# Ranks along the partitions, a one-pass row list, and two re-ordered products around the routing of a mixture of experts

**Profile.** The page is one execution under the profiler, slowest core; times in us unless marked ns, Lnnn a source line. Parts: engine busy times, 40 slices in busy tenths (PEclk is TensorE's granted clock), DMA queues, the critical chain, the costliest instruction groups (busy, mean ns, idle before and its releaser), DMA issues.

```text
span 734.8 us, 11144 instructions
## 1 busy us (share of the span) xinstructions
PE 666.5 (91%) x4092; PEld 555.1 (76%) x4092; DVE 380.4 (52%) x626; ACT 330.9 (45%) x598; POOL 231.5 (32%) x305
## 2 busy tenths in 40 slices
PE   4899999999999994599999999999999999948986
PEld 2676777667676762599999999999999999734334
DVE  4676676858677784743534344444435352114222
ACT  5675767666675773112534443433444252112002
POOL 8856446281725000051050505041321505210000
PEclk9999999999999998559999999999999999977998
DMA  8910220303020000037190918264462959759994
GB/s 205 380 23 24 64 72 16 87 1 87 23 65 31 13 22 23 0 79 259 33 290 0 295 29 246 77 201 123 156 166 107 267 218 284 252 184 400 381 371 175
DMA packets 71299, 105.24 MB, mean 143 GB/s; under 512 B 31000, under 2 KB 39192, under 8 KB 70864
## 3 DMA queue, kind: packets, MB, share of 16 engines
q1 hardware_dynamic: 62496, 86.17, 34.8%
q0 software_dynamic: 8752, 18.38, 10.5%
HBM read 87.54 MB, written 16.99 MB: 142 GB/s over the span
## 4 chain that ended last, share of the span: by engine, by line
PE 51%; DMA 3%; DVE 1%; SPq 1%; issue 1%; ACT 0%; DVEq 0%; POOLq 0%; ACTq 0%
PE psum_c L899 12%; PE psum_c L901 12%; PE psum_c L900 12%; DMA w_plain<-in_moe_w 2%; PE psum_d L1260 2%; PE psum_c L921 2%; PE psum_c L894 1%; PE psum_c L945 1%; PE psum_d L1208 1%; PE psum_c L933 1%; PE psum_c L935 1%; PE psum_c L934 1%; SPq L1187 1%; DMA x<-y_sums 1%; DMA y_sums<-y_rows,give 1%
## 5 line engine op out<-in xcount | busy, mean ns | idle before, releaser
L877 POOL DMA_INDIRECT y_sums<-y_rows,give x32 | 52.0, 1625 | 203.9 <-ACT y_rows L982 189.1
L450 DVE TENSOR_REDUCE row_max<-psum_a 128x1 f32<-128x768 f32 x96 | 91.6, 955 | 42.9 <-PE psum_a L549 42.5
L362 ACT ACTIVATE probs<-psum_a,row_max 128x768 f32<-128x768 f32 x96 | 86.6, 902 | 35.9 <-DVE row_max L450 34.8
L899 PE MATMUL psum_c<-x_hi,w_parts 128*128 128x416 f32 x256 | 91.4, 357 | 0.9 <-DVE x_lo L1025 0.7
L901 PE MATMUL psum_c<-x_lo,w_parts 128*128 128x416 f32 x256 | 90.5, 353 | 0.0
L900 PE MATMUL psum_c<-x_hi,w_parts 128*128 128x416 f32 x256 | 90.3, 353 | 0.0
L1041 DVE SCALAR_TENSOR_TENSOR h_lo<-psum_c,h_hi 128x416 fp32r<-128x416 f32 x64 | 37.8, 591 | 95.9 <-ACT h_hi L992 95.9
L1517 DVE TENSOR_TENSOR w_parts<-w_plain,w_parts 128x2048 fp32r<-128x2048 f32 x30 | 68.6, 2290 | 32.6 <-ACT w_parts L1495 32.6
L559 PE MATMUL psum_a<-ident,probs 128*128 128x128 f32 x576 | 81.2, 274 | 2.7 <-DVE p_t L454 2.3
L992 ACT ACTIVATE h_hi<-psum_c 128x416 fp32r<-128x416 f32 x64 | 33.2, 518 | 104.0 <-PE psum_c L901 104.0
L899 PE MATMUL psum_c<-h_hi,w_parts 128*128 128x416 f32 x224 | 79.9, 357 | 0.0
(11 more groups left out here) (234 smaller groups left out, 1066.4 us busy)
## 6 DMA issues: line engine op xcount, KB each, us to landing
w_plain<-in_moe_w SPq DMA_DIRECT2D x34, 1024.0 KB, 12.4
w_plain<-in_moe_w SPq DMA_DIRECT2D x12, 2048.0 KB, 13.2
soft_extra<-in_moe_w SPq DMA_DIRECT2D x2, 2048.0 KB, 23.9
y_sums<-zeros POOLq DMA_DIRECT2D x13, 256.0 KB, 10.1
early_room<-in_q SPq DMA_DIRECT2D x16, 192.0 KB, 4.1
early_room<-in_k SPq DMA_DIRECT2D x16, 192.0 KB, 4.0
early_room<-in_v SPq DMA_DIRECT2D x16, 192.0 KB, 2.5
x_rows<-x_all SPq DMA_DIRECT2D x8, 384.0 KB, 3.5
```

Of the source, the lines that this page charges most:

```text
L362: nc.scalar.activation(probs[step % RING][:, :, :], sc[step % 2], ACT.Exp, bias=row_max[:, step % 4:step % 4 + 1], accum_out=den[:, step % ...
L450: nc.vector.tensor_reduce(row_max[:, step % 4:step % 4 + 1], sc[step % 2], AX.XY, ALU.max, negate=True).then_inc(max_done, 1)
L877: nc.gpsimd.indirect_dma_start(out=dram["y"], out_offset=bass.IndirectOffsetOnAxis(ap=give[:, t:t + 1], axis=0), in_=y_rows[:, t, :], in_o ...
L899: nc.tensor.matmul(out, hi, a_hi, start=first, stop=False)
```

**Timings so far.**

- time, median of 3 runs: 739.46 us (736.71 to 739.62)
- the profiled execution: 736.52 us, span 734.8 us
- TensorE busy (matmul): 666.5 us, 91% of the span
- VectorE, ScalarE, GpSimd busy: 380.4, 330.9, 231.5 us
- mean granted TensorE clock: 0.958

**Reference program.**

```python
# attention: B, H, S, D = 2, 8, 768, 64
scores = np.where(mask, scale * q @ k.T, -1e9)
attn = exp(scores - max) / sum
x = (attn @ v) as rows of tokens                    # 1536 x 512

# mixture: E = 8 experts, F = 1024
logits = x @ w_gate
noisy_logits = logits + np.log1p(np.exp(x @ w_noise)) * noise
top2 = np.argpartition(-noisy_logits, 2, axis=1)[:, :2]
top2_w = softmax of the two chosen noisy logits
for e in range(E):
    for k in range(2):
        mask = top2[:, k] == e
        h = np.maximum(x[mask] @ w1[e], 0.0)
        out[mask] += top2_w[mask, k, None] * (h @ w2[e])

# then the soft mixture on out (phi, w1, w2), untouched here
```

**Modification.**

- The last group's product with V goes to another PSUM bank and is split into three tiles of 128 columns, issued at steps 94, 96 and 98; the groups' transposes back move to the bank that came free.
- Ranks: the sum of the chosen tokens over the 12 tiles is taken first (`picked`); two products with it give the totals and the counts of the partitions before (`above`). The running sum along the tiles stays on VectorE, and its result is added to `above` and the offsets in one row (`base`), with one more operation. The copies of ranks and totals out of PSUM go.
- The one-hot matrices of the row list are fp32r; the weights' product reads `left` as fp32 again.
- The gate values (`tot`, `value`) are computed after the list's matrices.
- In the experts stage the 24 weight products are placed around the transposes: 12, tile 0, 4, tile 1, 4, tiles 2 and 3, and the last 4; VectorE forms x_lo before it copies the weights.

```diff
@@ -148,6 +148,7 @@
     ASSIGN_AT = {5: (0, 1), 6: (2, 3), 7: (4,)}
     ROWS_AT = {8: 0, 10: 1}
     PV_AT = {2: (0, 1, 2), 5: (3, 4, 5)}
+    LAST_PV_AT = [STEPS - 2 + 2 * tile for tile in range(HALF)]
     N_SLOT, N_ACT, N_CUT = 8, 7, 4
 
     def slots_at(step):
@@ -203,10 +204,16 @@
         psum = ctx.enter_context(nc.psum_tensor("psum_a", [P, 8, 512], F32))
         sc = [psum[:, 0:2, 0:HALF * P], psum[:, 2:4, 0:HALF * P]]
         pt_a, pt_b = psum[:, 4, 0:HALF * P], psum[:, 5, 0:HALF * P]
-        pv = psum[:, 6, 0:HALF * P]
         prep = psum[:, 7, :]
-        back = prep[:, 0:HALF * P]
-        gate_ps = prep[:, HALF * P:HALF * P + GS * GE].rearrange("p (x e) -> p x e", e=GE)
+        GROUPS = 2 * s.UNITS
+
+        def pv_of(group):
+            return (psum[:, 6, :], prep)[group == GROUPS - 1][:, 0:HALF * P]
+
+        def back_of(group):
+
+            bank = (prep, psum[:, 6, :])[group >= GROUPS - 2]
+            return bank[:, 0:HALF * P], bank[:, HALF * P:HALF * P + GS * GE].rearrange("p (x e) -> p x e", e=GE)
 
         def prep_bank(unit, slot):
             early = {0: 0, 1: 1, 2: 2, 3: 3, HOT[0]: 4, HOT[1]: 5}
@@ -365,7 +372,7 @@
                     act.wait_ge(pv_done, step // GS - 1)
                     if step > 2 * GS:
                         act.wait_ge(back_done, step // GS - 2)
-                    nc.scalar.activation(out_t[:, :], pv, ACT.Copy).then_inc(out_copied, 1)
+                    nc.scalar.activation(out_t[:, :], pv_of(step // GS - 2), ACT.Copy).then_inc(out_copied, 1)
                 for u, slot in slots_at(step):
                     if slot in TURN:
                         copy_turned(u, slot)
@@ -462,6 +469,7 @@
                     nc.vector.reciprocal(rden[:, :], den2[:, :]).then_inc(x_link, 1)
                     dve.wait_ge(x_link, 2 * group + 2)
                     dve.wait_ge(back_done, group + 1)
+                    back, gate_ps = back_of(group)
                     t0 = group % 2 * HALF
                     ring = group // 2 % s.XRING
                     if t0 == 0 and group // 2 >= s.XRING:
@@ -561,7 +569,7 @@
                 if n % GS in PV_AT:
                     chunks = PV_AT[n % GS]
                     group = (step - GS - LAG - chunks[0]) // GS
-                    if group >= 0 and group < 2 * s.UNITS:
+                    if group >= 0 and group < GROUPS - 1:
                         par = group // 2 % 2
                         if chunks[0] == 0:
                             pe.wait_ge(copied_a, (group + 1) * GS)
@@ -572,12 +580,27 @@
                                 pe.wait_ge(out_copied, group)
                         for c in chunks:
                             for h in range(2):
-                                last = nc.tensor.matmul(pv[h * D:(h + 1) * D, :], v_raw[par][:, h, c, :], p_t[group % 2][:, c, h, :],
+                                last = nc.tensor.matmul(pv_of(group)[h * D:(h + 1) * D, :], v_raw[par][:, h, c, :], p_t[group % 2][:, c, h, :],
                                                         start=(c == 0), stop=(c == T - 1), tile_position=(0, h * D))
                         if chunks[-1] == T - 1:
                             last.then_inc(pv_done, 1)
+                if step in LAST_PV_AT:
+                    group, tile = GROUPS - 1, LAST_PV_AT.index(step)
+                    cols = slice(tile * P, (tile + 1) * P)
+                    pe.wait_ge(copied_a, group * GS + 2 * tile + 2)
+                    pe.wait_ge(copied_b, group * GS + 2 * tile + 2)
+                    if tile == 0:
+                        pe.wait_ge(x_done, group - 1)
+                    par = group // 2 % 2
+                    for c in range(T):
+                        for h in range(2):
+                            last = nc.tensor.matmul(pv_of(group)[h * D:(h + 1) * D, cols], v_raw[par][:, h, c, :], p_t[group % 2][:, c, h, cols],
+                                                    start=(c == 0), stop=(c == T - 1), tile_position=(0, h * D))
+                    if tile == HALF - 1:
+                        last.then_inc(pv_done, 1)
                 if n % GS == 1 and step >= 2 * GS:
                     group = step // GS - 2
+                    back, gate_ps = back_of(group)
                     pe.wait_ge(out_copied, group + 1)
                     if group > 0:
                         pe.wait_ge(x_done, group)
@@ -625,6 +648,8 @@
         gap, expo, tot = (sb(f"gate_{n}", [P, NT]) for n in ("gap", "exp", "sum"))
         run = [sb(f"run{j}", [P, 8 + NT, E]) for j in range(3)]
         chosen = run[0][:, 8:, :]
+        picked = sb("picked", [P, E])
+        base = sb("base", [P, E])
         rank = sb("rank", [P, NT, E])
         pick = sb("pick", [P, 2, NT, E])
         place = sb("place", [P, 2, NT])
@@ -632,13 +657,12 @@
         near = sb("near", [P, 2, NT])
         part_of = sb("part_of", [P, 2, NT])
         left, right, col_hot, value = shared.list_parts()
-        n_e = sb("n_e", [P, E])
         ccmp = sb("ccmp", [P, E, s.STEPS + 1])
         tiles = sb("tiles", [P, E])
         offs3 = sb("offs3", [P, E, E])
         offs = sb("offs", [P, E])
         psum = ctx.enter_context(nc.psum_tensor("psum_b", [P, 8, 512], F32))
-        ranks = psum[:, 6, 0:NT * E].rearrange("p (t e) -> p t e", t=NT)
+        above = psum[:, 6, 0:E]
         totals = psum[:, 7, 0:E]
         lists_ps = psum[0:s.TILE, 0, 0:s.COLS]
 
@@ -658,10 +682,8 @@
         @block.tensor
         def _(pe):
             pe.wait_ge(run_ready, 1)
-            flat = lambda y: y.rearrange("p t e -> p (t e)")
-            nc.tensor.matmul(flat(ranks), k["before"][:, :], flat(chosen), start=True, stop=False)
-            nc.tensor.matmul(flat(ranks), k["ones"][:, :], flat(run[2][:, 7:7 + NT, :]), start=False, stop=True)
-            nc.tensor.matmul(totals, k["ones"][:, :], run[2][:, 7 + NT, :], start=True, stop=True).then_inc(ranks_done, 1)
+            nc.tensor.matmul(totals, k["ones"][:, :], picked[:, :], start=True, stop=True)
+            nc.tensor.matmul(above, k["before"][:, :], picked[:, :], start=True, stop=True).then_inc(ranks_done, 1)
             for m in range(2 * NT):
                 pe.wait_ge(right_ready, m // GROUP + 1)
                 last = nc.tensor.matmul(lists_ps, left[:, m, :], right[:, m, :],
@@ -715,28 +737,20 @@
             v.tensor_tensor(gap[:, :], top[:, 1, :], top[:, 0, :], ALU.subtract).then_inc(gap_ready, 1)
 
             step(v.tensor_tensor(chosen, oh[:, 0, :, :], oh[:, 1, :, :], ALU.add))
+            v.tensor_reduce(picked[:, :], chosen.rearrange("p t e -> p e t"), AX.X, ALU.add).then_inc(run_ready, 1)
             for j in range(4):
                 a, b = run[(0, 1, 2, 1)[j]], run[(1, 2, 1, 2)[j]]
-                ins = v.tensor_tensor(b[:, 8:, :], a[:, 8:, :], a[:, 8 - 2 ** j:8 + NT - 2 ** j, :], ALU.add)
-                if j < 3:
-                    step(ins)
-            ins.then_inc(run_ready, 1)
-
-            dve.wait_ge(exp_ready, 1)
-            step(v.tensor_scalar(tot[:, :], expo[:, :], 1.0, 1e-9, ALU.add, ALU.add))
-            step(v.reciprocal(value[:, 1, 0, :], tot[:, :]))
-            step(v.tensor_tensor(value[:, 1, 1, :], value[:, 1, 0, :], expo[:, :], ALU.mult))
+                step(v.tensor_tensor(b[:, 8:, :], a[:, 8:, :], a[:, 8 - 2 ** j:8 + NT - 2 ** j, :], ALU.add))
+
             dve.wait_ge(ranks_done, 1)
-            step(v.tensor_copy(rank[:, :, :], ranks))
-            step(v.tensor_copy(n_e[:, :], totals))
-
             thr = k["thresh"][:, :].rearrange("p (a c) -> p a c", a=1)
-            step(v.tensor_tensor(ccmp[:, :, :], n_e[:, :].rearrange("p (a c) -> p a c", c=1).to_broadcast([P, E, s.STEPS + 1]),
+            step(v.tensor_tensor(ccmp[:, :, :], totals.rearrange("p (a c) -> p a c", c=1).to_broadcast([P, E, s.STEPS + 1]),
                                  thr.to_broadcast([P, E, s.STEPS + 1]), ALU.is_ge))
             step(v.tensor_reduce(tiles[:, :], ccmp[:, :, :], AX.X, ALU.add))
             step(v.tensor_tensor(offs3[:, :, :], k["earlier"][:, :, :], tiles[:, :].rearrange("p (a e) -> p a e", a=1).to_broadcast([P, E, E]), ALU.mult))
             step(v.tensor_reduce(offs[:, :], offs3[:, :, :], AX.X, ALU.add))
-            step(v.scalar_tensor_tensor(rank[:, :, :], row3(offs[:, :]), float(s.CHUNK), rank[:, :, :], ALU.mult, ALU.add))
+            step(v.scalar_tensor_tensor(base[:, :], offs[:, :], float(s.CHUNK), above, ALU.mult, ALU.add))
+            step(v.tensor_tensor(rank[:, :, :], run[2][:, 7:7 + NT, :], row3(base[:, :]), ALU.add))
             step(v.tensor_tensor(pick[:, :, :, :], rank[:, :, :].rearrange("p (j t) e -> p j t e", j=1).to_broadcast([P, 2, NT, E]), oh[:, :, :, :], ALU.mult))
             step(v.tensor_reduce(place[:, :, :], pick[:, :, :, :], AX.X, ALU.add))
             both = lambda y: y[:, :, :].rearrange("p j t -> p (j t)")
@@ -760,6 +774,10 @@
             v.tensor_copy(shared.counts[:, 0, :], tiles[0:1, :])
```

(36 more changed lines are left out.)

**Effect.** Change in run time: -0.55%.

The changed kernel takes 733.77 us (median of 7 runs, 732.90 to 736.25) against 737.91 us for the kernel before (7 runs, 736.71 to 739.62). The ratio is 0.9945, 95% interval 0.9929 to 0.9960: 4.1 us faster, between 3.0 and 5.2.

A forecast was written before the change was run, and what follows sets the result against it. It took the chain through TensorE and VectorE from attention to the experts as the bound, gains reaching the end almost whole. Ranks -1.6, list -2.4, experts' start -0.5, tail +0.5 gave -4.0: 735.5 us from 739.46, range 732.5 to 738.5.

The forecast's parts named there:

- Ranks: Routing: two 8-column products run beside the running sums, the comparison follows at about 295.9 instead of 297.76; 1.6 us won.
- Row list: Routing: one fp32r pass instead of two lets TensorE keep pace, ending some 0.5 us behind VectorE; 2.4 us won.
- Experts' start: Before the first expert product: four products behind the transposes fill TensorE's 0.71 us wait but exceed it; 0.5 us won.
- Attention's tail: Last group's value product split in three: parts cost 1.7 us each, 5.1 against 4.09, some 0.5 of gaps filled; 0.5 lost.
- The sum: Whole kernel: -1.6 - 2.4 - 0.5 + 0.5 = -4.0 us, so 735.5 from 739.46.
- faster by over 0.5%: Whole kernel's time: chance 0.52 of this outcome, against 0.44 for within and 0.04 for slower.
- The rival that fell: the clock: Experts' start, follow-up rival: most of the 4.1 us comes from a better clock state and work moved from before the list.
- The forecast's way to end slower: Split tail costs 3 us on TensorE, narrow fp32r saves nothing, clock rises microseconds later in expert products: 742 us; slower 0.04.

**Why the prediction was right, and where its terms were not.**

**The main cause.** The path from attention's end to the first expert product runs through single operations on VectorE and TensorE in turn, and the change takes 5.4 us out of it: 1.54 us with the ranks, 2.29 with the row list, 1.14 at the experts' start, 0.39 in attention's tail. Each was seen both ways. With the ranks' products put back alone, the stretch to the places took 11.94 us (10.47 with the change, 12.01 before); with the list in fp32 alone, the rows were written 11.77 us after the places (9.40, 11.69); with the weight products ahead of the transposes again, 12.06 us lay between the first of them and the first expert product (10.92, 12.06); with the last product with V in one piece, the tail took 22.45 us (22.07, 22.46). The others stayed each time. The experts' stage behind it is dense TensorE work and took 321.3 to 321.6 us in all eight traces (two of the kernel before, one of the changed, five with parts undone), so it passes the gain on whole. Ranks and row list are the greater half: with these two alone the kernel ran at 0.9959 of the time before (0.9933 to 0.9984), with all of the change at 0.9945.

**Ranks: right (1.6 us forecast, 1.54 measured).** The running sum along the tiles was on VectorE before as well; what stood behind it was TensorE's wide products, which only then could start, and two copies. With the counts summed first, the two 8-column products run beside the running sums, and the first comparison came 8.63 us into routing instead of 10.36. The forecast left out that summing the counts comes ahead of the running sums on VectorE; that took 0.24 us. One more operation gave 0.19 back. With the ranks' products put back VectorE waited 1.54 us for TensorE (by chance the figure of the gain) and then made the two copies again. The move of the gate values was never undone alone: with the ranks' products put back and the gate values still moved, the comparison came 10.29 us into routing, so there the move was worth 0.07 us, since before it stood under a wait.

**Row list: right (2.4 forecast, 2.29 measured).** In fp32 the list's 24 products took 8.58 us as 48 instructions, more than VectorE needs to make their operands, and VectorE waited 2.5 to 3.0 us before it could write the rows. In fp32r they are 24 instructions; the last of them ended at 309.0, VectorE's moved gate work at 308.98, and the rows were written from 309.12. So the gain is the old wait of 2.97 us less the 0.6 us of gate work now in its place. Both engines arrive together, so a quicker list product alone should win 0.1 us at most (argued from these times, not tried). In the timed runs this term can't be seen: with the list back in fp32 the kernel took 734.52 us, 0.75 above the changed kernel.

**Experts' start: right in direction, too small (0.5 forecast, 1.14 measured).** The step that failed was to price the gap at the idle time of 0.71 us that the row of the first expert product shows, and to take off 0.2 because the four moved products last longer than the gap. They have to run in either place, so what they exceed it by costs nothing. The idle time leaves out what follows the start of the last transposes: the pipeline's end, the copy to x_hi and the difference x_lo together kept 0.91 us free of new TensorE work (12.06 us less 8.36 of weight products and 2.79 of transposes, at 174 ns each). All of that was filled, and the products in pieces took 8.13 us in place of 8.36; why they were quicker no run shows.

**Attention's tail: wrong in sign (0.5 us lost forecast, 0.39 won).** The step that failed was the price of a part: the forecast took weight loads, 12 pairs at 0.14 us, as the limit, 1.7 us a part. A part took 1.46 us, 61 ns an instruction where a load's row shows 70, so three parts cost 0.29 us more than the whole and not 1.0. Against it stand the wait of 0.34 us for the last copies, which the second part now fills, and the small gaps before the parts: 0.7 us in all, where the forecast had 0.5.

**The sum: right partly by luck.** The terms as measured give 5.4 us, the forecast's 4.0, the times 4.1 with 5.2 at the edge of the interval. The two badly sized terms were both too low, by 1.5 us together, and the times came 1.3 us short of the traces; that the two nearly cancel is luck. The forecast gave "faster by over 0.5%" a chance of 0.52, and the measured 0.55%, with an interval from 0.40 to 0.71, leaves that open too. The six kernels with some or all of the change should, by the sums of the stretches that it touches, be 4.2 us faster than before on average, and by their ratios they are 3.5. Attention took 2.3 us more in the trace of the changed kernel than in the first of the kernel before, and that is not of the change: the kernel before, run again, had 1.9 of them. It goes with TensorE's clock at the start of attention, where the products' quicker pace began 3.3 us after the first score product in the first of these traces and 9.1 to 9.3 us after it in the other two. The soft mixture is another matter. From the end of the experts to the end the kernel before had 88.5 and 86.7 us, the kernels with the change 87.9 to 90.6, mean 89.4. A good part of it goes with a second dip of the clock: in four traces, all with the change, the granted clock fell to 0.50 once more for 3.4 us at the stage's largest group of products, and the stage took 89.3 to 90.6 us; in the four without it (two of the kernel before, two with the change) 86.7 to 89.0. Whether the change makes that dip more likely, or it was chance, eight traces don't tell, and it stays open.

**The rival that fell: the clock.** TensorE runs at the lower of its two levels (granted 0.50, 1.2 GHz) from routing into the first expert products, and one could put the gain down to an earlier return of the full one: it came 3.0 us after the first expert product before and 1.9 us after it with the change. Over the eight traces it came from 1.0 us before that product to 4.4 us after it, and the experts took 321.3 to 321.6 us regardless. With it 1.0 us before, TensorE waited 1.59 us for VectorE at the third group of products, with it 3.0 us after, 0.20: VectorE is cutting weights for 4.48 us, and sets when that group may start; 6.40 us lay between the first expert product and that group both times. The forecast's way to end slower needed a tail 3 us longer, nothing won by fp32r and a clock that rises some microseconds later; the first two didn't happen, and a rise 1 to 1.4 us later than before (4.0 and 4.4 us after the first expert product, in two kernels with parts undone) cost at most 0.1 us.

The Trainium skill, page "TensorE: Matmul & The Clock Gate", section "What's actually happening", says that the window in which the chip judges TensorE's activity runs free of the kernel, so that the moment of the change varies from run to run. By that, the clock's return would move without any change of the kernel, and these traces agree: in two traces of the very same kernel it came 3.0 and 3.5 us after the first expert product, and at the start of attention 3.3 and 9.1 us after the first score product.

**What to carry to other kernels.**

Where stages are joined by a chain of short operations, measure each stretch between two events in both traces, and not the whole spans: here the stretches around routing repeat to 0.1 us where the time of one kernel spreads over 6 (735.6 to 741.8 us in 19 runs of the kernel before). When one engine waits at the end of such a chain, look at what the other does once per instruction: here half the instructions for a list of small integers in fp32r was worth 2.3 us, and a sum before the product and not behind it 1.5. And put independent products behind the last transposes that another engine waits on; count the free time there from start to start (here 0.91 us), as the idle column shows less of it (0.71). And before a difference between two traces is put down to the change, look whether the clock changed at the same moments in both.

**What the runs showed of the hardware.**

- A one-hot product of 104 x 60 in fp32r starts every 0.18 us at half clock, as one instruction, about the same as each of the two instructions of the fp32 product (8.36 us for 48, 174 ns): at this size the type decides by the number of instructions alone. From the changed kernel's timeline of TensorE, one product and the first three, which begin together and end 0.35 us apart, two starts later:

```profile
302.79 0.38 PE L689 MATMUL psum_b<-list_right,list_left 128*104 128x60 f32 x1 [5.02 <-DVE list_right L772]
```

```profile
302.79 0.73 PE L689 MATMUL psum_b<-list_right,list_left 128*104 128x60 f32 x3 [5.02 <-DVE list_right L772]
```

- The clock's return fell between 1.0 us before the first product of the experts and 4.4 us after it, over eight traces, and the length of that stage stayed within 0.3 us. At the start of attention, products at the lower pace for 4 to 6 us longer went with a stretch some 2 us longer (244.1 against 245.8 to 246.4 us).
- The same two matmul groups of the soft mixture, at the same place in the program (the tokens' sum into slots and the slots' first layer), took 4.26 and 13.94 us in the first trace of the kernel before and 5.35 and 15.64 in that of the changed kernel; over the eight traces the second took 13.94 us in four, two of them of the kernel before, and 15.4 to 15.6 in the other four. These four are the traces with a second dip of the granted clock, to 0.50 for 3.4 us, at that group (in the changed kernel from 682.0 to 685.4). The granted clock was 1.00 and 0.91 in the same eight microseconds, which hold 1.4 us of that dip:

```profile
684.00:692.00 8.00, 8.00 (x80) 2.97 (x76) 2.10 (x7) 0.00 (x0) 0.00 (x0) 1.00 1.02 377
```

```profile
684.00:692.00 8.00, 8.00 (x75) 2.79 (x71) 0.00 (x0) 0.00 (x0) 0.00 (x0) 0.91 0.97 340
```

(stretches of the kernel before, then of the changed kernel; busy time of TensorE, its weight loads, VectorE, ScalarE and GpSimd, then granted clock, DMA share and GB/s). Much of it is taken up again by a later wait for weights: the changed kernel had 2.1 us of such waits there, the kernel before 3.7.
